# Attention and two expert layers on one core: slot numbers in two arrays, sends over four pairs, routing steps around the logits, longer warming

## What was changed

The slot numbers of even batches stay in `slot_idx`, those of odd batches go to `slot_idx_odd`, and each of the two has a semaphore of its own that counts its sends. The six sends of a batch are issued over four pairs: one ahead of the first mask of every pair, behind VectorE's scan of the next pair's decays, and one more at the end of the first two. (The diff leaves out the pass for unsafe decays, which does not run on these inputs.) The sends of the last two batches are issued behind the last pair. VectorE's routing steps at pairs 1 and 3 are split in two, one part ahead of the pair's logit sum and one behind it. The warming ahead of the first rows of both layers is counted by `JUNK_B`, and its first number goes from 6 to 9 turns of ten multiplications.

```diff
@@ -121,7 +121,7 @@
         slot_e = sb("slot_e", [P, C, E])
         next_slot = sb("next_slot", [P, 1, E])
         cols = sb("cols", [P, 12, C])
-        slot_idx = sb("slot_idx", [P, C], U32)
+        slot_idx, slot_idx_odd = sb("slot_idx", [P, C], U32), sb("slot_idx_odd", [P, C], U32)
         out_idx = sb("out_idx", [P, MIXED_SLOTS], U32)
         scored = sb("scored", [P, MIXED_SLOTS, E + 1])
         plan_f = sb("plan_f", [1, 5, E])
@@ -235,6 +235,7 @@
                 "xt", "xt_copied", "logit", "logit_read", "sq", "sq_read", "sq_ok", "root", "shift", "exp", "onehot", "rank", "slot", "sent")}
 
         gs = [gate_sems(0), gate_sems(1)]
+        batch_sent = [sem(f"batch_sent{i}") for i in range(2)]
 
         safe_ready, safe_summed, safe_known = sem("safe_ready"), sem("safe_summed"), sem("safe_known")
         exact_gs = gate_sems("x")
@@ -476,7 +477,8 @@
                         sp.wait_ge(f["turned"], MIXED_SLOTS * u + turned_at_start)
                         settle(sp)
                         sp.wait_ge(f["kept"], u + 1)
-                        sp.wait_ge(gs[0]["sent"], 16 * C * B)
+                        for sent in batch_sent:
+                            sp.wait_ge(sent, 16 * C * B // 2)
                         settle(sp)
                         load_mixed(size, e * REG + j * LARGE + small * (0 if size == SMALL else SMALL))
 
@@ -637,39 +639,43 @@
                 pool.tensor_copy(carry[:, :, 0:C - 1], decay[:].rearrange("p (o c x) -> p o c x", o=1, c=C)[:, :, 0:C - 1, P - 1]
                                  .to_broadcast((P, D, C - 1))).then_inc(carry_ready, 1)
 
-            def send_chunks(b, chunks, s=gs[0]):
-                pool.wait_ge(s["slot"], b + 2)
+            def send_chunks(b, chunks):
+                pool.wait_ge(gs[0]["slot"], b + 2)
                 settle(pool)
                 for c in chunks:
-                    pool.indirect_dma_start(
-                        sorted_rows[0], bass.IndirectOffsetOnAxis(ap=slot_idx[:, c:c + 1], axis=0),
-                        rows[0 if s is exact_gs else b % 3][:, c, :], None, bounds_check=E * REG - 1, oob_is_err=False).then_inc(s["sent"], 16)
-
-            def send_batch(b, s=gs[0]):
-                send_chunks(b, range(C), s)
+                    send_chunk(c, (slot_idx, slot_idx_odd)[b % 2], rows[b % 3], batch_sent[b % 2])
+
+            def send_chunk(c, index, source, sent):
+                pool.indirect_dma_start(
+                    sorted_rows[0], bass.IndirectOffsetOnAxis(ap=index[:, c:c + 1], axis=0),
+                    source[:, c, :], None, bounds_check=E * REG - 1, oob_is_err=False).then_inc(sent, 16)
 
             carry_decay(0)
             for g in range(PAIRS):
                 b, hp = g // HP, g % HP
+                if b > 1:
+                    pool.wait_ge(inv_ready, min(g + 2, PAIRS))
+                    settle(pool)
+                    send_chunks(b - 2, (hp,))
                 mask(g, 0)
-                if b > 1 and hp == 0:
-                    send_chunks(b - 2, (2, 3))
                 mask(g, 1)
-                if b > 1 and hp == 0:
-                    send_chunks(b - 2, (4, 5))
                 if g + 1 < PAIRS:
                     carry_decay(g + 1)
+                if b > 1 and hp < C - HP:
+                    send_chunks(b - 2, (HP + hp,))
                 if hp == 1 and b > 2:
                     pool.wait_ge(rows_copied, HP * b + 1)
                     settle(pool)
                     ch.link(batch_tokens(b))
-                if b > 0 and hp == 3:
-                    send_chunks(b - 1, range(C) if b == B - 1 else (0, 1))
-            send_batch(B - 1)
+            for b in (B - 2, B - 1):
+                send_chunks(b, range(C))
 
             def exact_pass():
                 with pool.Fori(0, B) as b:
-                    send_batch(b, exact_gs)
+                    pool.wait_ge(exact_gs["slot"], b + 2)
+                    settle(pool)
+                    for c in range(C):
+                        send_chunk(c, slot_idx, rows[0], exact_gs["sent"])
                 pool.wait_ge(exact_gs["sent"], 16 * C * B)
 
             if_unsafe(pool, exact_pass)
@@ -924,7 +930,7 @@
             turn_pair(PAIRS - 1)
             pe.wait_ge(safe_known, 1)
             rank(gs[0], B + 1, C, ps_rank, ps_count)
-            JUNK_A, JUNK_B, JUNK_C = (2, 2), (6, 6), 1
+            JUNK_A, JUNK_B, JUNK_C = (2, 2), (9, 6), 1
             keep_warm(bank_a, JUNK_A[0])
 
             def exact_pass():
@@ -1153,7 +1159,7 @@
 
                 act.wait_ge(y_turned, g + 1)
                 if g % HP == 0 and g // HP > 2:
-                    act.wait_ge(gs[0]["sent"], 16 * C * (g // HP - 2))
+                    act.wait_ge(batch_sent[(g // HP - 3) % 2], 16 * C * ((g // HP - 3) // 2 + 1))
                 act.activation(y_rows(g).rearrange("p (a c) x -> p a c x", a=2), ps_turned[:, :, :, 0:2 * D], ACT.Copy).then_inc(rows_copied, 1)
 
             def copy_scores(g, half):
@@ -1431,14 +1437,18 @@
                     emb_norm(ch)
                 if hp == 1 and b > 0:
                     norm_total(ch, b - 1)
-                    pick(ch, gs[0], logit_sum[(b - 1) % 2])
+                    pick_shift(ch, logit_sum[(b - 1) % 2])
                 if hp == 2 and b > 0:
                     route_norm(ch, b - 1, gs[0])
                 if hp == 3 and b > 0:
                     scale_logits(ch, gs[0])
-                    place_gates_slots(ch, gs[0], b - 1, rows[(b - 1) % 3])
+                    sum_slots(ch)
                 if g > 0:
                     add_logits(ch, g - 1, rows_copied)
+                if hp == 1 and b > 0:
+                    pick_first(ch, gs[0])
+                if hp == 3 and b > 0:
+                    place_gates_slots(ch, gs[0], b - 1, rows[(b - 1) % 3])
                 if last:
                     sum_squares(ch, g - 1)
 
@@ -1478,11 +1488,15 @@
 
                 return ap.rearrange("p (c o) -> p c o", o=1).to_broadcast((P, nt, E))
 
-            def pick(ch, s, scores):
-
-                mx, first_i = cols[:, 0, :], cols[:, 1, :]
+            def pick_shift(ch, scores):
+
+                mx = cols[:, 0, :]
                 ch.link(dve.tensor_reduce(mx, scores[:, :, 0:E], AX.X, ALU.max))
                 ch.link(dve.tensor_tensor(shifted[:], scores[:, :, 0:E], bc(mx, C), ALU.subtract))
+
+            def pick_first(ch, s):
+
+                first_i = cols[:, 1, :]
                 ch.link(dve.scalar_tensor_tensor(out=tie[:], in0=shifted[:], scalar=0.0, in1=order[:], op0=ALU.is_equal, op1=ALU.mult))
                 ch.link(dve.tensor_reduce(first_i, tie[:], AX.X, ALU.min))
                 dve.tensor_tensor(onehot_b[:], order[:], bc(first_i, C), ALU.is_equal).then_inc(s["onehot"], 1)
@@ -1503,18 +1517,24 @@
                 ch.link(dve.tensor_copy(rows[:, :, TOKEN], tokens_of_batch[:]))
                 ch.link(dve.tensor_scalar(tokens_of_batch[:], tokens_of_batch[:], float(S), None, ALU.add))
 
-            def place_gates_slots(ch, s, u, rows):
-
-                total = cols[:, 2, :]
+            def sum_slots(ch):
+
                 ch.link(dve.tensor_tensor(slot_e[:], slot_e[:], onehot_b[:], ALU.mult))
                 ch.link(dve.tensor_reduce(cols[:, 3, :], slot_e[:], AX.X, ALU.add))
+
+            def place_gates_slots(ch, s, u, rows):
+
+                total = cols[:, 2, :]
                 dve.wait_ge(s["exp"], u + 1)
                 ch.link(dve.tensor_reduce(total, expd[:], AX.X, ALU.add))
                 ch.link(dve.tensor_scalar(total, total, 1e-9, None, ALU.add))
                 ch.link(dve.reciprocal(rows[:, :, GATE], total))
-                if s is gs[0] and u > 0:
-                    dve.wait_ge(s["sent"], 16 * C * u)
-                dve.tensor_scalar(slot_idx[:], cols[:, 3, :], BIG, None, ALU.add).then_inc(s["slot"], 1)
+                index = slot_idx
+                if s is gs[0]:
+                    index = (slot_idx, slot_idx_odd)[u % 2]
+                    if u > 1:
+                        dve.wait_ge(batch_sent[u % 2], 16 * C * (u // 2))
+                dve.tensor_scalar(index[:], cols[:, 3, :], BIG, None, ALU.add).then_inc(s["slot"], 1)
 
             def route_norm(ch, b, s):
 
@@ -1548,12 +1570,14 @@
                     ch.link(dve.tensor_scalar(safe[:], safe[:], SAFE_DECAY, None, ALU.is_ge))
                     dve.tensor_copy(safe_b[:], safe[:]).then_inc(safe_ready, 1)
             add_logits(ch, PAIRS - 1, y_turned)
-            pick(ch, gs[0], logit_sum[(B - 1) % 2])
+            pick_shift(ch, logit_sum[(B - 1) % 2])
+            pick_first(ch, gs[0])
             sum_squares(ch, PAIRS - 1)
             norm_total(ch, B - 1)
             place_ranks(ch, gs[0], B - 1)
             route_norm(ch, B - 1, gs[0])
             scale_logits(ch, gs[0])
+            sum_slots(ch)
             place_gates_slots(ch, gs[0], B - 1, rows[(B - 1) % 3])
 
             def count_rows(ch, m):
```

(11 more changed lines are left out.)

## The computation

```python
# attention: q, k, v, f_logit are (4, 8, 768, 48)
f = 1.0 / (1.0 + np.exp(-f_logit))
for t in range(S):
    state = f[:, :, t, :, None] * state + np.einsum('bhd,bhe->bhde', k[:, :, t], v[:, :, t])
    y[:, :, t] = np.einsum('bhd,bhde->bhe', q[:, :, t], state)

# first layer: x is (3072, 384), 8 experts, hidden size 1024
logits = xn @ en.T / tau                      # both normalised by their rows' norms
expert_idx = np.argmax(logits, axis=1)
gate_w = softmax(logits)[np.arange(N), expert_idx]
for e in range(E):
    mask = expert_idx == e
    out[mask] = gate_w[mask, None] * (np.maximum(x[mask] @ w1[e], 0.0) @ w2[e])

# second layer: rows with x @ w_skip > 0 take x + gate * expert(x), the others stay x
```

## Where the time went without the edit

| what | value |
|---|---|
| time, median of 3 (lowest to highest) | 673.08 us (672.89 to 674.63) |
| the profiled execution, its own time | 670.93 us |
| its span in the profile | 668.9 us |
| TensorE busy with matmuls | 622.6 us (93%) |
| VectorE, ScalarE, GpSimd busy | 432.4, 311.3, 174.0 us |
| granted TensorE clock, mean | 0.974 of full speed |
| attention | 0 to about 172 us |
| last routing, plan, first rows | about 172 to 201 us |
| indirect sends of the first layer (L644) | 24, 28.8 us in all |

### One profiled run, no edit

How to read it: one execution, slowest core, us unless ns; L and a number is a source line. 1 busy time by engine, 2 the same in 40 slices (tenths; PEclk the granted TensorE clock), 3 DMA queues, 4 the chain that set the end, 5 groups by cost and what they waited for, 6 DMA issues and landing times.

```text
span 668.9 us, 15546 instructions
## 1 busy us (share of the span) xinstructions
PE 622.6 (93%) x4935; PEld 583.9 (87%) x4936; DVE 432.4 (65%) x953; ACT 311.3 (47%) x519; POOL 174.0 (26%) x204
## 2 busy tenths in 40 slices
PE   4999999999359999999999999994999999999997
PEld 4888888888359999999999999893999999999997
DVE  5887999998457494746474666644466457457752
ACT  3676677766204453343434344431454436436640
POOL 8222245262430004223122315053111110110111
PEclk9999999999769999999999999997899999999999
DMA  9999978651245171826161635521476364475610
GB/s 151 135 185 200 212 133 175 123 146 21 74 145 197 65 259 41 279 73 232 56 232 60 243 127 185 190 69 64 144 267 202 126 228 143 150 247 168 211 39 24
DMA packets 144217, 100.68 MB, mean 151 GB/s; under 512 B 106319, under 2 KB 135098, under 8 KB 144176
## 3 DMA queue, kind: packets, MB, share of 16 engines
q1 hardware_dynamic: 137008, 87.42, 49.3%
q0 software_dynamic: 7168, 12.73, 5.4%
HBM read 79.46 MB, written 30.08 MB: 164 GB/s over the span
## 4 chain that ended last, share of the span: by engine, by line
PE 85%; DVE 5%; issue 3%; DMA 2%; SPq 2%; POOL 1%; ACT 1%; DVEq 0%; POOLq 0%
PE bank_a L980 8%; PE bank_a L981 7%; PE bank_a L982 7%; PE banks_y L991 4%; PE banks_y L989 4%; PE banks_y L990 4%; PE banks_s L823 3%; PE bank_b L980 3%; PE banks_y L844 2%; PE bank_b L982 2%; PE bank_b L981 2%; PE bank_b L773 2%; PE banks_y L836 2%; PE banks_s L1002 2%; PE bank_b L989 2%
## 5 line engine op out<-in xcount | busy, mean ns | idle before, releaser
L1400 DVE TENSOR_TENSOR w_lo<-raw_w,w_hi 128x768 fp32r<-128x768 f32 x128 | 115.1, 953 | 32.5 <-ACT w_hi L1122 32.4
L1122 ACT ACTIVATE w_hi<-raw_w 128x768 fp32r<-128x768 f32 x128 | 99.1, 835 | 10.0 <-issue 10.0
L980 PE MATMUL bank_a<-x_hi,w_hi 128*128 128x384 f32 (+2 forms) x288 | 97.8, 340 | 1.5 <-DVE x_lo L1785 0.9
L981 PE MATMUL bank_a<-x_lo,w_hi 128*128 128x384 f32 (+2 forms) x288 | 95.5, 331 | 0.0
L982 PE MATMUL bank_a<-x_hi,w_lo 128*128 128x384 f32 (+2 forms) x288 | 95.5, 331 | 0.0
L678 POOL DMA_INDIRECT sorted_rows<-row_send,slot_idx x32 | 34.0, 1061 | 201.9 <-DVE slot_idx L1729 194.6
L688 POOL DMA_INDIRECT out<-row_send,out_idx x24 | 24.1, 1002 | 171.2 <-DVE row_send L1796 158.5
L980 PEld LDWEIGHTS bank_a<-x_hi,w_hi 128*128 128x128 f32 x288 | 54.2, 188 | 6.5 <-issue 4.2
L1321 ACT ACTIVATE h_hi<-bank_a 128x384 fp32r<-128x384 f32 (+1 forms) x48 | 21.6, 449 | 73.4 <-PE bank_a L982 73.4
L982 PEld LDWEIGHTS bank_a<-x_hi,w_lo 128*128 128x128 f32 x288 | 54.2, 188 | 0.9
L981 PEld LDWEIGHTS bank_a<-x_lo,w_hi 128*128 128x128 f32 x288 | 54.3, 188 | 0.8
(11 more groups left out here) (273 smaller groups left out, 1539.2 us busy)
## 6 DMA issues: line engine op xcount, KB each, us to landing
raw_w<-in_moe_w SPq DMA_DIRECT2D x30, 1536.0 KB, 7.5
sorted_rows<-pad_row SPq DMA_DIRECT2D x8, 582.0 KB, 3.8
raw_f<-in_f_logit SPq DMA_DIRECT2D x32, 144.0 KB, 4.0
raw_k<-in_k SPq DMA_DIRECT2D x32, 144.0 KB, 3.8
raw_q<-in_q SPq DMA_DIRECT2D x32, 144.0 KB, 4.1
raw_v<-in_v SPq DMA_DIRECT2D x32, 144.0 KB, 3.2
xs<-sorted_rows SPq DMA_DIRECT2D x11, 388.0 KB, 3.5
xs<-sorted_rows SPq DMA_DIRECT2D x19, 194.0 KB, 3.0
```

Of the source, the lines that this page charges most:

```text
L980: pe.matmul(bank, hi, x_hi[:, kd, 0:size], start=(kd == 0), stop=False)
L981: pe.matmul(bank, hi, x_lo[:, kd, 0:size], start=False, stop=False)
L1122: act.activation(w_hi[:, sl, :], raw_w[:, sl, :], ACT.Copy).then_inc(w_split_hi, 1)
L1400: dve.tensor_tensor(w_lo[:, sl, :], raw_w[:, sl, :], w_hi[:, sl, :].bitcast(F32), ALU.subtract).then_inc(w_split_lo, 1)
```

## Timing with the edit

Change in run time: -0.39%.

The changed kernel takes 672.36 us (median of 20, 669.40 to 673.99) against 674.93 us of the kernel before timed beside it (median of 20, 672.89 to 677.17). The ratio is 0.9961, with a 95% interval of 0.9950 to 0.9972: 2.6 us faster. The profiled execution took 672.41 us, its span is 670.6 us.

The account below looks back on a forecast made before the run. TensorE was taken as nearly the limit up to 164 us, with nothing overlapping the larger term behind the last pair. Terms -1.3 - 3.7 - 0.1 = -5.1 us gave 668.0 us, range 665.5 to 671.0.

Parts of the forecast that it names:

- The array term: Behind the last pair: with its own slot array the last batch's first send, plan and row load come earlier, -3.7 us.
- spreading the sends and taking the logits first should remove about half: In the head pairs, 80 to 164 us: about half of TensorE's 2.7 us of idle time goes, -1.3 us.
- the strongest way to the other side: In eight pairs, sends push the first mask onto VectorE's decay step: 7.6 us, giving 676.9 us; slower had chance 0.04.
- The warming term: Before the first rows: longer warming starts at plan time, ends close to their arrival, +0.3 to -0.4 us, taken as -0.1.

## Review

### Why the prediction was wrong

The prediction gave 668.0 us, between 665.5 and 671.0 us, and the kernel took 672.4 us. It was faster, as forecast, but by 2.6 us instead of 5.1 us. **The main cause of the measured outcome is the second slot array: put into the kernel before alone, it took the time from 674.5 to 670.9 us. The longer warming, which outlasts the arrival of the first rows, gave 1.6 us of that back, and the spread sends and split routing brought nothing that the runs resolve where the change put them.**

- *The array term, 3.7 us, had the right mechanism, and its exact size is partly luck.* The claim was that the last batch's slots wait only for the previous batch's sends to land, and that what follows moves with the first send. The array alone gained 3.7 us, between 2.4 and 4.8 us by the interval. The first send of the last batch moved as forecast, from 183.54 to 179.95 us in the changed kernel. But that the load of the first rows moves with it by the same 3.7 us did not hold in full: counted from the last pair's copy, the load came 2.7 us earlier with the array alone and 3.0 us earlier in the changed kernel, since 4.5 us instead of 3.6 us passed from the start of the last send to the load. Why is open.
- *The step "spreading the sends and taking the logits first should remove about half", 1.3 us, failed.* TensorE was busy for 81.3 of the 84 us in both kernels. The sends did come off VectorE's scans (at most 2.63 us before, now about 1.0 us each on average). But a send ahead of a pair's first mask (GpSimd's masking of the pair's scores) pushes the mask onto VectorE's decay steps: the first of them took 1.35 us on average instead of 1.07 us before and 0.95 us undisturbed. That is the mechanism the prediction named as the strongest way to the other side, priced at 7.6 us for eight pairs. On VectorE it came to less than a third of that: eight steps take 10.8 us against 8.5 us in the kernel before, 2.3 us. With the sends put behind the copy of the decays instead, and with no wait for the scan, the eleven last pair intervals fell from 107.1 to 105.3 us and TensorE's wait of 1.2 us for a mask was gone. The term was thus there to be had, 1.8 us and so larger than forecast. The routing split alone removed TensorE's 1.8 us of waits for the logit sum, and its waits for the state and the masks grew by 2.0 us instead.
- *The warming term, taken as -0.1 us, was mis-sized through its start; it measured +1.6 us.* It rested on the plan moving with the first send. The plan's first step did (180.36 instead of 184.05 us), but the plan took 8.5 us instead of 5.4 us, so the warming began 0.6 us earlier and not 3.7 us. The price of the length was right: from the same start, 90 multiplications took 8.01 us and 60 took 5.98 us, 2.0 us more, as forecast. The 60 themselves took 0.5 us longer than before (5.98 against 5.45 us). After 13.7 us of idle TensorE before and 11.7 us in the changed kernel, the granted clock was at the lower level, 1.2 GHz, from 189 to 194 us in both (0.50 in the windows); from 194 to 195 us it was at 2.4 GHz before (0.99) and still at 1.2 GHz in the changed kernel (0.50). The end at 197.2 us is 2.5 us behind the rows. With 60 multiplications back, the kernel took 670.8 us. That the length is harmful only with the late start is shown by the array alone with 90 multiplications: 670.7 against 670.9 us.
- *The two failed steps hang on one placing.* Moving nothing but the sends in the changed kernel shortened the pairs by 1.8 us, brought the plan back from 8.6 to 5.2 us, and the 90 multiplications again ended 1.25 us ahead of the rows. Together the kernel ran in 668.3 us instead of the 671.9 us measured beside it. Why the placing slows the plan is open.
- *The base moved.* The three executions given for the kernel before had a median of 673.1 us; twenty had 674.9 us. Of the 4.4 us between the forecast and the measured time, 1.8 us is that, and 2.5 us the sum. The steps measured singly (-3.7, 0 and +1.6 us) add up to -2.1 us, against -2.6 us measured, which is as near as runs of this spread allow.

The Trainium skill, "SBUF — State Buffer", section "Who interferes with whom", states that a VectorE instruction with two SBUF inputs contends with a GpSimd instruction that reads SBUF, through ports which it calls an exclusive lock. The traces agree that the two contend: the decay step, with both inputs in SBUF, grew from 0.96 to 1.50 us beside a mask, and the mask from 0.86 to 1.53 us, while VectorE's step that makes `k_up`, with one input in PSUM, took its usual 0.93 us beside a send.

### What to carry to other kernels

In this kernel a send on GpSimd cost time through the mask that it pushed onto a VectorE step with two SBUF inputs; when spreading work, look at what stands behind each new place, not only at what the old place collided with, and try first the idle stretch of the engine behind the last step that others wait for (here behind the copy of the decays). A warming of fixed length is a bet on two times, its start and the arrival of the data: compute both for the kernel after the change, and make it end with a small wait for the data on the trace rather than with none. Time the parts of a combined change singly, since here one part of four (the second array) carried the whole gain and another (the longer warming) took almost half of it back.

### What the runs showed that was not expected

- The plan, a chain of short VectorE steps (most 0.15 us each), ran with pauses of 0.2 to 1.1 us in every kernel that had a send ahead of the first mask of every pair, tens of microseconds after most of those sends, and with none in the others: 7.0 to 8.6 us in five traces against 5.1 to 5.4 us in nine for the same steps. With the two arrays VectorE runs the same program whether the sends are spread or in their old groups, yet the plan took 7.3 us with the one and 5.2 us with the other. What also parts the five from the nine is when a packet of the instruction queue q14 moved: 8.7 us ahead of the plan in the five, at its start in the nine. The cause is open.
- Moving the sends behind the copy of the decays, with one slot array and nothing else changed, gained 2.7 us (674.4 to 671.6 us), about as much as the whole change, though only 1.4 to 2.0 us of it shows in the pairs.
- With 60 multiplications of warming, TensorE was back at the lower clock when the rows came in two traces of nine (0.85 us for three transposes) and still at the higher one in seven (0.49 us). That is worth 0.7 us on the way to the first product (3.5 us from the first transpose in the kernel before, 2.8 us with the array alone), and the trace of the kernel before is one of the two.
- Executions of the same first part start attention 1.5 us apart (first output copied at 25.0 or 26.4 us), against about 4 us between the shortest and longest time of one kernel. Times of single executions can't part effects of this size.
